# Rows of the third and later slots loaded by strips and transposed by VectorE in 32x32 blocks

### Which function is being tuned?

```python
# batch 2, 8 heads, 768 positions, head width 64: 1536 tokens of 512 numbers; E = 8, F = 1024
x = attention(q, k, v).transpose(0, 2, 1, 3).reshape(1536, 512)
e_idx = argmax(x @ w_gate, axis=1)
for e in range(E):
    mask = e_idx == e
    h = maximum(x[mask] @ w1[e], 0.0)        # 512 -> 1024
    out[mask] = gate_w[mask, None] * eom[mask, e, None] * (h @ w2[e])   # 1024 -> 512
return ((out @ w_a) * (out @ w_b)) @ w_out   # d_ff = 1536
```

### Which lines change?

A new load brings the rows of slots 2 and later in five DMAs: the two tag columns, and four strips. Strip c fills 32 partitions of `slot_x` with columns 128c to 128c + 127 of all 128 rows, as runs of 128 numbers. One VectorE transpose of 32x32 blocks then writes the transposed rows into the same PSUM bank. Slots 0 and 1 keep their load and TensorE's transposes. As the blocks give another order of the 512 columns (column 4p + k on partition p of part k), w1 is loaded in that order, and TensorE's remaining transposes take strided columns. On SyncE the first pass of the loop is written out. In the attention stage GpSimd issues the six blank-row writes after score steps 1, 2, 3, 6, 7 and 8, and the four quarters of the first w1 after 9, 10 and 11 (two), instead of after 4, 7, 9 and 11.

```diff
@@ -52,6 +52,9 @@
 SLOTS = MAX_SLOTS + 2
 REGION = NTOK + P
 ROW = DM + 2
+STRIP = 32
+STRIPS = P // STRIP
+TURNED = 16 * (STRIPS + 1)
 HALF = 4096
 WARM_UP = 12
 CHUNK = 512
@@ -305,8 +308,9 @@
 
         def piece_source(n):
             if n < 2 * E:
-                w = w1_d if n % 2 == 0 else w2_d
-                return w[n // 2].rearrange("(k p) n -> p k n", p=P)
+                if n % 2 == 0:
+                    return w1_d[n // 2].rearrange("(p k) n -> p k n", p=P)
+                return w2_d[n // 2].rearrange("(k p) n -> p k n", p=P)
             if n == 2 * E + 1:
                 return wout_d[0:8 * P, :].rearrange("(k p) n -> p k n", p=P)
             if n == 2 * E + 4:
@@ -465,6 +469,15 @@
             def store_slot(s):
                 sp.dma_start(y_sorted[bass.ds(s * P, P), :], slot_y[:]).then_inc(s_ys, 16)
 
+            def load_turned(s):
+
+                first_row = sp.value_load(table[0:1, bass.ds(s + SLOTS, 1)], min_val=0, max_val=E * REGION - P)
+                sp.dma_start(slot_x[:, DM:ROW], x_sorted[bass.ds(first_row, P), DM:ROW]).then_inc(s_sx, 16)
+                for c in range(STRIPS):
+                    sp.dma_start(slot_x[c * STRIP:(c + 1) * STRIP, 0:DM].rearrange("t (r d) -> t r d", r=STRIPS),
+                                 x_sorted[bass.ds(first_row, P), c * P:(c + 1) * P].rearrange("(r t) d -> t r d", r=STRIPS)
+                                 ).then_inc(s_sx, 16)
+
             for par in range(2):
 
                 sp.wait_ge(s_scat[par], 16 * ((CLOSED + 1 - par) // 2))
@@ -475,21 +488,25 @@
                 sp.wait_ge(s_scat[par], 16 * (T // 2))
             sp.dma_start(slot_x1[:], x_sorted[bass.ds(second_row, P), :]).then_inc(s_sx1, 16)
             sp.wait_ge(s_tag, 1)
-            load_slot(2, slot_x, s_sx)
+            load_turned(2)
             n = sp.value_load(table[0:1, 2 * SLOTS:2 * SLOTS + 1], min_val=E, max_val=MAX_SLOTS)
             sp.wait_ge(s_padi, 1)
             pad_rows(sp, EARLY_SLOTS)
             sp.wait_ge(s_sx1, 16)
-            sp.wait_ge(s_sx, 32)
+            sp.wait_ge(s_sx, 16 + TURNED)
             for e in range(EARLY_SLOTS):
                 pad_rows(sp, e)
             for e in range(E):
                 sp.wait_ge(s_pads[e], 16)
-            with sp.Fori(1, MAX_SLOTS) as s:
+            sp.wait_ge(s_tag, 3)
+            load_turned(3)
+            sp.wait_ge(s_yc, 1)
+            store_slot(0)
+            with sp.Fori(2, MAX_SLOTS) as s:
                 with sp.If(s < n):
                     with sp.If(s + 1 < n):
                         sp.wait_ge(s_tag, s + 2)
-                        load_slot(s + 2, slot_x, s_sx)
+                        load_turned(s + 2)
                     sp.wait_ge(s_yc, s)
                     store_slot(s - 1)
             sp.wait_ge(s_yc, n)
@@ -581,11 +598,11 @@
             pool.wait_ge(s_const, 6)
             for j in range(1, 12):
                 pool.wait_ge(s_qkdone, j)
-                if j in (4, 7, 9, 11):
-                    load_quarter(0, (4, 7, 9, 11).index(j))
-                elif j < 10:
-                    row = early_rows[(1, 2, 3, 5, 6, 8).index(j)]
+                if j in (1, 2, 3, 6, 7, 8):
+                    row = early_rows[(1, 2, 3, 6, 7, 8).index(j)]
                     pool.dma_start(x_sorted[row:row + P, :], zeros[:]).then_inc(s_blank, 16)
+                for i in {9: (0,), 10: (1,), 11: (2, 3)}.get(j, ()):
+                    load_quarter(0, i)
 
 
 
@@ -698,8 +715,9 @@
             keep_warm(WARM_UP)
 
             def transpose_x(source):
+                columns = source[:, 0:DM].rearrange("p (n k) -> p k n", k=KD)
                 for k in range(KD):
-                    last = nc.tensor.transpose(sxT_ps[:, k * P:(k + 1) * P], source[:, k * P:(k + 1) * P], ident[:])
+                    last = nc.tensor.transpose(sxT_ps[:, k * P:(k + 1) * P], columns[:, k], ident[:])
                 last.then_inc(s_sxT, 1)
 
             def weights(e, m):
@@ -870,8 +888,6 @@
             transpose_x(slot_x1)
             down_part(range(5, KF1 - 1), *first_down)
             slot_up(1, second)
-            pe.wait_ge(s_sx, 32)
-            transpose_x(slot_x)
             down_part(range(KF1 - 1, KF1), *first_down).then_inc(s_mm2, 1)
             transpose_h(1)
             with pe.Fori(2, MAX_SLOTS) as s:
@@ -879,8 +895,6 @@
                     e = pe.value_load(table[0:1, bass.ds(s, 1)], min_val=0, max_val=E - 1)
                     e_before = pe.value_load(table[0:1, bass.ds(s - 1, 1)], min_val=0, max_val=E - 1)
                     slot_up(s, e)
-                    pe.wait_ge(s_sx, 16 * s + 16)
-                    transpose_x(slot_x)
                     slot_down(s - 1, e_before)
                     transpose_h(s)
             for j in range(CT):
@@ -1117,7 +1131,7 @@
                         convert(e + 1, 0, wbuf[:, bass.ds((e + 1) & 1, 1), 0, 0, :])
                     relu(s)
                     split_x(s + 1)
-                    act.wait_ge(s_sx, 16 * s + 16)
+                    act.wait_ge(s_sx, TURNED * s + 16)
                     keep_tags(s + 1, slot_x)
                     copy_y(s - 1)
                     split_h(s)
@@ -1441,6 +1455,13 @@
                 V.tensor_tensor(slot_xT[:, 1].rearrange("p k n -> p (k n)"), sxT_ps[:],
                                 slot_xT[:, 0].rearrange("p k n -> p (k n)").bitcast(F32), ALU.subtract).then_inc(s_sxl, 1)
 
+            def turn_x(s):
+
+                dve.wait_ge(s_sx, TURNED * (s - 1) + 16)
+                dve.wait_ge(s_sxl, s)
+                V.transpose(sxT_ps[:].rearrange("p (k r t) -> p r k t", k=KD, r=STRIPS),
+                            slot_x[:, 0:DM].rearrange("p (r d k) -> p r k d", r=STRIPS, k=KD)).then_inc(s_sxT, 1)
+
             def split_h(s):
                 dve.wait_ge(s_hTh, s + 1)
                 V.tensor_tensor(slot_hT[:, 1].rearrange("p k n -> p (k n)"), hT_ps[:],
@@ -1521,6 +1542,7 @@
                 e = dve.value_load(table[0:1, bass.ds(s, 1)], min_val=0, max_val=E - 1)
                 e_before = dve.value_load(table[0:1, bass.ds(s - 1, 1)], min_val=0, max_val=E - 1)
                 other = bass.ds((e + 1) & 1, 1)
+                turn_x(s + 1)
                 with dve.If(e != e_before):
                     convert(e + 1, 0, wbuf[:, other, 0, 0, :], wbuf[:, other, 0, 1, :])
                 split_x(s + 1)
```

### What does the profiler show before the change?

One profiled execution on the slowest core, in us unless ns is written; L12 is line 12 of the kernel. 1 busy time (PEld: TensorE's weight loads), 2 busy tenths in 40 slices (PEclk: granted clock), 3 DMA queues, 4 the chain that ended last, 5 costly groups with the idle time before them and its releaser, 6 DMA issues.

```text
span 621.6 us, 10701 instructions
## 1 busy us (share of the span) xinstructions
PE 593.9 (96%) x3210; PEld 481.8 (78%) x3211; DVE 366.7 (59%) x852; ACT 290.5 (47%) x590; POOL 102.1 (16%) x203
## 2 busy tenths in 40 slices
PE   8699999987999999999899999999999999999995
PEld 6476676765888888888688888888888888888884
DVE  7488888885455545446525611187577776775420
ACT  4488788565445654656624522154322322331321
POOL 7144343630001001000400511000200000000102
PEclk9799999999899999999999999999999999999998
DMA  8878898749457656674950411101221112100011
GB/s 232 253 247 259 234 276 259 235 156 351 169 184 243 225 191 202 208 263 171 331 209 35 136 35 35 67 2 34 102 67 36 35 34 69 34 1 0 29 40 69
DMA packets 39175, 89.52 MB, mean 144 GB/s; under 512 B 3296, under 2 KB 14688, under 8 KB 38752
## 3 DMA queue, kind: packets, MB, share of 16 engines
q0 software_dynamic: 13552, 55.09, 26.2%
q1 hardware_dynamic: 25584, 33.94, 18.3%
HBM read 71.66 MB, written 17.36 MB: 143 GB/s over the span
## 4 chain that ended last, share of the span: by engine, by line
PE 75%; DVE 8%; DMA 6%; ACT 4%; issue 3%; SPq 1%; POOL 1%; ACTq 0%; POOLq 0%; DVEq 0%
PE wide L932 18%; PE wide L712 8%; PE wide L714 8%; PE wide L713 8%; PE bank L712 7%; PE bank L714 7%; PE bank L713 7%; DVE score L1348 3%; DMA k_sb<-k_in 2%; ACT prob L1027 2%; PE wide L814 2%; PE bank L773 1%; DMA raw<-wab_in 1%; DMA x_sorted<-zeros 1%; PE wide L751 1%
## 5 line engine op out<-in xcount | busy, mean ns | idle before, releaser
L932 PE MATMUL wide<-x_op,w_op 128*128 128x512 f32 x504 | 118.1, 389 | 0.0
L932 PEld LDWEIGHTS wide<-x_op,w_op 128*128 128x128 f32 x504 | 94.6, 188 | 19.6
L1433 DVE TENSOR_TENSOR wbuf<-raw,wbuf 128x2048 f32 (+1 forms) x36 | 80.9, 2288 | 35.4 <-ACT wbuf L1050 35.4
L1050 ACT ACTIVATE wbuf<-raw 128x2048 f32 (+1 forms) x36 | 67.0, 1907 | 17.8 <-issue 7.8
L1027 ACT ACTIVATE prob<-score,negmax 128x256 f32<-128x256 f32 x96 | 47.9, 502 | 25.3 <-DVE negmax L1348 25.3
L1169 ACT ACTIVATE prod_s<-prod 128x512 fp32r<-128x512 f32 x24 | 15.3, 637 | 92.6 <-DVE prod L1633 74.0
L712 PE MATMUL wide<-wbuf,slot_xT 128*128 (+1 forms) x128 | 51.5, 403 | 3.5 <-DVE slot_xT L1441 2.2
L712 PE MATMUL bank<-wbuf,slot_hT 128*128 (+1 forms) x128 | 52.5, 410 | 0.9 <-DVE slot_hT L1476 0.5
L1446 DVE TENSOR_TENSOR slot_hT<-wide,slot_hT 128x1024 fp32r<-128x1024 f32 x15 | 18.4, 1224 | 56.6 <-ACT slot_hT L1072 56.6
L714 PE MATMUL bank<-wbuf,slot_hT 128*128 (+1 forms) x128 | 50.8, 397 | 0.0
L713 PE MATMUL bank<-wbuf,slot_hT 128*128 (+1 forms) x128 | 50.5, 394 | 0.0
(11 more groups left out here) (230 smaller groups left out, 1245.6 us busy)
## 6 DMA issues: line engine op xcount, KB each, us to landing
raw<-w_in POOLq DMA_DIRECT2D x12, 2048.0 KB, 9.4
raw<-w_in POOLq DMA_DIRECT2D x16, 512.0 KB, 5.9
raw<-wab_in POOLq DMA_DIRECT2D x3, 2048.0 KB, 10.1
w_raw<-wab_in SPq DMA_DIRECT2D x12, 512.0 KB, 3.5
k_sb<-k_in SPq DMA_DIRECT2D x12, 448.0 KB, 6.3
slot_x<-x_sorted SPq DMA_DIRECT2D x17, 257.0 KB, 2.8
y_sorted<-slot_y SPq DMA_DIRECT2D x16, 257.0 KB, 6.1
y_sorted<-zeros SPq DMA_DIRECT2D x12, 257.0 KB, 5.2
```

Of the source, the lines that this page charges most:

```text
L932: last = nc.tensor.matmul(bank, w[left], t[right], start=fresh and not (k or left or right), stop=done and k == 1 and left == 1, skip_grou ...
L1050: nc.scalar.activation(dst, src if len(dst.shape) == 2 else src.unsqueeze(1), ACT.Copy).then_inc(s_hi[m], 1)
L1433: last = V.tensor_tensor(low[..., o:o + PART], src if len(hi.shape) == 2 else src.unsqueeze(1), hi, ALU.subtract)
```

### How long did it take before?

| what | value |
|---|---|
| median of three runs | 623.5 us |
| the profiled execution's own time | 623.23 us |
| its span in the trace | 621.6 us |
| mean granted TensorE clock | 0.988 of full |
| TensorE matmul busy | 593.9 us (96%) |
| VectorE busy | 366.7 us (59%) |
| ScalarE busy | 290.5 us (47%) |
| GpSimd busy | 102.1 us (16%) |
| share of the chain that ended last | PE 75%, DVE 8%, DMA 6%, ACT 4%, issue 3% |

### Did it help?

New time over old: 1.0087, so slower.

The changed kernel took 626.26 us (median of 8, 623.74 to 627.99) against 622.31 us for the kernel before in the same set: ratio 1.0087, 95% interval 1.0051 to 1.0122. (The two medians alone stand at 1.0063; the ratio with its interval is the measure used throughout.) It is slower by 0.9%, inside the 2% bound, where 616.5 us had been forecast. In a later set of executions of the same two kernels the ratio was 1.0129 (1.0081 to 1.0176). TensorE lost matmul work and yet the kernel became longer.

What follows compares the result with a forecast made beforehand. TensorE was taken to bound the slot stage. From 623.5 us, minus 6.6 (transposes), plus 2 (loop start), minus 2 (attention) gave 616.9, stated as 616.5 us, 8 times in 10 between 607 and 626 us.

Steps and rivals of the forecast that it cites:

- The gain on TensorE: Slot stage, slots 2 to 16: fifteen groups of x transposes leave TensorE's path, 0.44 us each, 6.6 us in all.
- In the steady loop both fit into slack: Steady slot passes: VectorE's added operation (near 0.7 us per slot) and the longer five-issue load cost no time.
- VectorE's wait for strips to hold up every pass: Slot loop: the condition named for a kernel slower by over 2%, given chance 0.05.
- The start of the loop: Slot 3: VectorE waits for rows before splitting weights, so TensorE waits later and longer at the up product; 2 us lost net.
- The attention term: Attention's 5.4 us wait for keys: keys land about 3 us sooner, close-set quarters may return 1 us; 2 us gained.

### Why was the prediction wrong?

The forecast was 616.5 us: 6.6 us gained from fifteen groups of TensorE transposes, 2 us lost when the loop over slots starts, 2 us gained in attention. Measured was 626.26 us, 0.9% above the kernel before (622.31 us beside it).

**The main cause.** VectorE's new transpose stands at the head of each pass, ahead of the split of the next expert's w1. It waits there for the slot's rows, and everything behind it on VectorE waits too. In the changed kernel this came to 32.0 us of standing still; the split of 4.46 us came late, the low part of the next slot's rows behind it came late, and TensorE waited 12.5 us, in eight places, at the up product (2.2 us in two places before). With the transpose moved behind the split and nothing else changed, the slot stage (from the first matmul of slot 1's up product to the first transpose of slot 15's h, 187.2 us before) fell from 195.3 to 186.5 us and the ratio to the kernel before from 1.0087 (1.0129 in a second set) to 0.9995 (0.9943 to 1.0048). The Trainium skill, "PSUM — Partial Sum Buffer", section "Engine vs sequencer instructions", calls the queue of VectorE strict first-in first-out; the trace agrees, with a split whose input was ready at 147.7 us and which began at 153.49, behind a transpose that waited 10.60 us.

**The gain on TensorE: right, but a little small.** A transpose group was put at 0.44 us from start to start. Passes without a change of expert went from 12.28 to 11.78 us, 0.50 us each.

**"In the steady loop both fit into slack": the step that failed.** I compared VectorE's busy time with the length of a pass and found room. The room is of no use when the new work has to wait at a fixed place in the order. In the eight passes from slot 4 to slot 11, the stage should have lost about 4 us of length; it became 0.7 us longer (98.24 us before, 98.93 after). The four passes in which TensorE did not wait at the up product took 11.78 us each, the four in which it did 12.71 to 13.24; ahead of three of these VectorE had waited about 4 us for rows. The new operation itself was put near 0.7 us and took 1.10, which matters less.

The load had no time of its own in the prediction. The kernel before issued the rows of one steady pass at 196.31, had them 2.8 us later, and used them only at 205.94. The changed kernel began to issue them at 195.25 and could transpose only at 204.15, 8.9 us later. Its median from issue to landing on the page (KB each, median us) says nothing of this:

```profile
slot_x<-x_sorted SPq DMA_DIRECT2D x60, 64.0 KB, 3.1
```

What tells the passes apart is which request goes first. In the kernel before, rows asked for at the same time as 2 MB of weights or 0.9 us ahead of them landed after 2.5 to 2.8 us in the steady passes. In the kernel that loads whole rows in one DMA, rows asked for 2.3 us behind the weights landed after 7.5 to 8.0 us, and rows asked for 12.6 us or more behind them after 2.6 to 2.7 us. The changed kernel put its rows 2.3 us behind the weights in every second pass, since the request for rows hangs on VectorE's transpose, and this stands behind the split of w2, whose end releases the weights. With the transpose moved behind the split of w1 the rows were still asked for 2.3 us behind the weights, but VectorE's wait for them fell from 32.0 to 7.2 us. No run put the request for rows back ahead of the weights, so what that alone would give is not shown.

I had also said that a slower kernel would need VectorE's wait for strips to hold up every pass. That was for slower by over 2%; waits in every second pass, with those at slot 3 and in the last slots, were enough for 0.9%.

**The start of the loop: the mechanism was right, the size too small.** I said that VectorE would wait for the rows of slot 3 before it splits weights, and that this costs 2 us. TensorE's wait was 5.67 us with a stretch of half clock behind it. From slot 2's up product to slot 3's transposes of h the kernel before took 28.06 us and the changed one 30.98: 2.9 us net, or 3.9 us beside the two removed groups of transposes. The rows were also asked for later: 16.1 us after the start of the stage, against 13.1 before.

**The last slots: left out.** From slot 11 to slot 15 the stage became 4.2 us longer (51.62 to 55.80), the largest single part. It begins as the same delay passed on through a buffer: GpSimd may load the next weights only when VectorE has split the last ones, and so asked for them 13.3 us after slot 11's transposes of h, where the kernel before took 10.8.

GpSimd and ScalarE of the changed kernel there:

```profile
284.41 0.55 POOL L549 DMA_DIRECT2D raw<-wab_in  x1 [16.12 <-DVE wbuf L1447]
...
293.85 3.71 ACT L1064 ACTIVATE wbuf<-raw 128x2048 f32 x2 [5.28 <-DMA raw<-wab_in]
```

ScalarE stands 5.28 us for this load (2.00 us before), its relu behind it is late, and TensorE waits 2.29 us for the relu. The 1.83 us at the next up product were there before too. With the transpose behind the split the weights were asked for after 10.1 us, ScalarE waited 1.11 us and the wait for the relu was gone, yet the stretch still took 54.05 us: the transpose itself now came late there, and TensorE waited 3.36 us at slot 14 and 1.38 us at slot 15. So moving it repairs only part of this stretch.

**The attention term: no gain in the median.** The forecast took 2 us from a wait for keys of 5.4 us. In the profiled execution the moved fills did what was said and more: the slot stage began 6.1 us earlier. With the same fills, though, other kernels' profiled executions began it between 131.0 and 135.6 us. But the new places of the blank rows and quarters alone, on the kernel before, gave 618.48 us against 617.67, ratio 0.9999 (0.9948 to 1.0049). The profiled execution of the kernel before took 623.23 us and began its stage at 137.73; in another set executions of the same kernel took as little as 615.98 us. As the rest of the program behind the stage took 296.6 to 296.8 us in every profile, such an execution (its span was 614.2 us), with the same stage of 187.2 us, would have begun it near 130.3 us, an estimate from these times, and can hardly contain the wait. That the wait comes in some executions only fits this, but both profiled ones with the old fills have it, so it stays open. What is measured is that the median did not move.

**The sum by the stage.** The four parts of the stage give 0.3 us up to slot 2, 2.9 at slot 3, 0.7 in the eight passes and 4.2 at the end: 8.1 us. The changed kernel in a second set (ratio 1.0129) and the same kernel with the old places of the fills (1.0125) lost 8.0 and 7.7 us of some 618 us, which agrees. The first comparison (1.0087) shows less; its kernel before had a median of 622.31 us, where two other sets had 617.67 and 619.08 us. Of the strips themselves: one DMA of whole rows (which leaves the blocks in a wrong arrangement and serves for time only), with the transpose in its changed place, gave 621.01 us and a stage of 189.6 us; with the transpose behind the split as well, 615.32 us, ratio 0.9938, and a stage of 182.5 us. So the order cost 7 to 9 us of the stage and the strips 4 to 6 us, the two not quite independent. Both together explain why the removed work, fifteen groups of 0.50 us, brought a loss. What still holds TensorE for 6.3 us with both altered, above all 3.6 us at slot 14, was read (the transpose stands there behind a split whose weights are late) but not tried.

### What carries over to other kernels?

When work moves from the limiting engine to one with room, look at the place in the other engine's order, not at its busy share: list what the new instruction waits for, when that arrives in the worst pass, and what stands behind it. Put an instruction that waits for a transfer behind work that is already possible, and ask how late the old consumer had asked for the same data. Look at which of two transfers is asked for first, before and after the change. Take a small transfer's time from the passes in which it follows a large load, not from the median of its group, and a wait that only one profiled execution shows is not yet a term of the sum.

### What did the runs show of the hardware?

The transpose of 128x512 float32 by 32x32 blocks into PSUM took 1.10 us on VectorE, where a subtraction of the same size takes 0.68 us; TensorE's four 128x128 transposes cost its path 0.50 us. The Trainium skill, "VectorE: DVE Perf Modes", section "The three transpose paths", has VectorE's blocks faster than TensorE's transpose for one 128x128 of bf16 (311 against 390 ns); for float32 and PSUM as target the trace here has it the other way, 1.10 us against 0.60 us for the row of four. Four strip issues and the tag issue took 2.2 us of SyncE's queue (a row of 1.88 us and one of 0.35), where one issue of whole rows took 0.35 us. A load of 257 KB landed after 2.5 to 2.8 us when it was issued with or just ahead of a load of 2 MB from GpSimd (the steady passes of the kernel before), and after 7.5 to 8.0 us when it was issued 2.3 us behind one (the kernel with whole rows).
